# Attention, first head of each pair: the place of the products of p and v beside the two groups of transposes

**Trace summary.** How to read it: one execution, slowest core, us unless ns; L and a number is a source line. 1 busy time by engine, 2 the same in 40 slices (tenths; PEclk the granted TensorE clock), 3 DMA queues, 4 the chain that set the end, 5 groups by cost and what they waited for, 6 DMA issues and landing times.

```text
span 779.5 us, 14047 instructions
## 1 busy us (share of the span) xinstructions
PE 770.6 (99%) x4539; PEld 687.6 (88%) x4540; DVE 575.9 (74%) x944; ACT 404.0 (52%) x803; POOL 541.0 (69%) x451
## 2 busy tenths in 40 slices
PE   8999999999999999999999999999999999999997
PEld 5899999999998688888888888899999999999996
DVE  5988988988998898999873707256666766665575
ACT  7878877878887434334343443253334443332330
POOL 6898988988984244364463646598778989768742
PEclk9999999999999999999999999999999999999999
DMA  7473363364233386777774221223222224221202
GB/s 205 121 199 99 106 183 108 101 173 123 61 98 118 102 261 203 233 251 252 220 244 149 82 68 41 68 82 109 69 77 72 68 73 158 68 69 57 78 1 81
DMA packets 50495, 96.12 MB, mean 123 GB/s; under 512 B 18144, under 2 KB 20192, under 8 KB 50448
## 3 DMA queue, kind: packets, MB, share of 16 engines
q1 hardware_dynamic: 43712, 78.80, 33.6%
q0 software_dynamic: 3856, 11.33, 4.7%
q10 hardware_dynamic: 2880, 5.39, 1.9%
HBM read 82.72 MB, written 11.30 MB: 121 GB/s over the span
## 4 chain that ended last, share of the span: by engine, by line
PE 92%; issue 3%; DVE 2%; POOL 1%; DMA 1%; ACT 1%; POOLq 1%; DVEq 0%; ACTq 0%
PE bank L1985 10%; PE bank L1984 10%; PE bank L1983 10%; PE bank L2056 9%; PE bank L2016 9%; PE bank L1796 8%; PE bank L2060 4%; PE bank L2023 4%; PE bank L1759 4%; PE bank L1780 4%; PE bank L1813 4%; PE bank L1815 3%; PE bank L1837 2%; PE bank L2030 2%; PE bank L1721 2%
## 5 line engine op out<-in xcount | busy, mean ns | idle before, releaser
L966 ACT ACTIVATE pT_hi<-bank 128x384 fp32r<-128x384 f32 x192 | 87.7, 491 | 36.1 <-PE bank L1796 33.3
L1259 DVE TENSOR_TENSOR pT_lo<-bank,pT_hi 128x384 fp32r<-128x384 f32 x192 | 99.4, 548 | 9.4 <-ACT pT_hi L966 9.1
L1291 DVE TENSOR_REDUCE neg_max<-bank 128x1 f32<-128x768 f32 x96 | 91.2, 951 | 17.5 <-PE bank L1780 16.9
L799 POOL TENSOR_TENSOR xT_lo<-xT_raw,xT_hi 128x512 fp32r<-128x512 f32 x18 | 27.5, 1527 | 100.2 <-ACT xT_raw L1029 100.2
L1796 PE MATMUL bank<-ident,probs 128*128 128x128 f32 x576 | 94.1, 276 | 0.3 <-DVE pT_lo L1259 0.3
L986 ACT ACTIVATE probs<-bank,neg_max 128x768 f32<-128x768 f32 x96 | 86.8, 904 | 6.1 <-DVE neg_max L1291 5.3
L1796 PEld LDWEIGHTS bank<-ident,probs 128*128 128x128 f32 x576 | 74.8, 151 | 6.3 <-issue 0.8
L488 DVE TENSOR_TENSOR w_split<-stage,w_split 128x1024 fp32r<-128x1024 f32 x56 | 78.8, 1412 | 1.8
L2056 PE MATMUL bank<-w_split,hT_hi 128*128 (+1 forms) x304 | 77.2, 396 | 0.0
L2016 PE MATMUL bank<-w_split,xT_hi 128*128 (+1 forms) x304 | 75.4, 390 | 0.2
L2016 PEld LDWEIGHTS bank<-w_split,xT_hi 128*128 128x128 f32 x304 | 57.0, 188 | 12.6 <-issue 0.8
(11 more groups left out here) (340 smaller groups left out, 2134.6 us busy)
## 6 DMA issues: line engine op xcount, KB each, us to landing
stage<-w SPq DMA_DIRECT2D x64, 512.0 KB, 4.7
k_raw<-kT SPq DMA_DIRECT2D x32, 192.0 KB, 3.4
q_raw<-qT SPq DMA_DIRECT2D x32, 192.0 KB, 3.6
stage<-w_a SPq DMA_DIRECT2D x12, 512.0 KB, 3.3
stage<-w_b SPq DMA_DIRECT2D x12, 512.0 KB, 3.2
stage<-w_out SPq DMA_DIRECT2D x12, 512.0 KB, 3.5
sorted_y<-y_sb ACTq DMA_DIRECT2D x19, 257.0 KB, 3.5
q_pair<-qT SPq DMA_DIRECT2D x8, 384.0 KB, 4.5
```

The costliest lines, as they stand in the source:

```text
L966: act.activation(pT_hi[:, half, part * GT:(part + 1) * GT, j * P:(j + 1) * P], pT_ps[part].rearrange("p (k q) -> p k q", q=P), ACT.Copy).t ...
L1259: dve.tensor_tensor(pT_lo[dst], pT_ps[part].rearrange("p (k q) -> p k q", q=P), pT_hi[dst].bitcast(F32), ALU.subtract).then_inc(s_pl, 1)
L1291: dve.tensor_reduce(neg_max[:, qt % 2:qt % 2 + 1], scores[qt % 2][:, 0:S], AX_X, ALU.max, negate=True).then_inc(s_max, 1)
```

**Old kernel.**

| | before |
|---|---|
| median of three runs | 781.24 us |
| the profiled execution's own time | 781.25 us |
| its span in the trace | 779.5 us |
| TensorE (PE) busy | 770.6 us, 99% |
| VectorE (DVE) busy | 575.9 us, 74% |
| ScalarE (ACT) busy | 404.0 us, 52% |
| chain that ended last | PE 92%, issue 3%, DVE 2% |
| transposes, line 1796 | 94.1 us in 576 matmuls |
| low parts, line 1259 (DVE) | 99.4 us in 192 instructions |

**Reference program.**

```python
mask = q_assign[:, :, :, None] == k_assign[:, :, None, :]     # nearest centroid of each q and k row
scores = scale * np.matmul(q, k.transpose(0, 1, 3, 2))        # B=2, H=8, S=768, D=64
scores = np.where(mask, scores, -1000000000.0)
attn = np.exp(scores - np.max(scores, axis=-1, keepdims=True))
attn = attn / (np.sum(attn, axis=-1, keepdims=True) + 1e-09)
return np.matmul(attn, v)
...
x = _moe_ref(x=attn_out as rows of 512, **moe_kwargs)         # 1536 tokens, 8 experts
return _moe2_ref(x=x, **moe2_kwargs)                          # (x @ w_a) * (x @ w_b) @ w_out
```

**Modification.** In passes 2 and 5 of the first head of a pair, the two products of the first key tile are no longer made between groups A and B of the transposes. They stand at the head of the other products of the half, behind group B, as they already do in the second head of each pair. No instruction is added or left out.

```diff
-            def transpose_probs(n, slot, pT_ps=pT_ps, pp=None, first_sim=(None, None), back=None, values=None):
+            def transpose_probs(n, slot, pT_ps=pT_ps, pp=None, first_sim=(None, None), back=None):
                 pe.wait_ge(s_exp, n + 1)
                 for part, done in ((0, s_TA), (1, s_TB)):
-                    if values is not None and part == 1:
-                        probs_v(*values, (0,))
                     if not static(n) or 1 <= n < G * QT - 1:
                         pe.wait_ge(s_pl, 2 * n - 1 + part)
...
                     if before or qt >= 2:
-                        values = None
-                        if apart and qt % GT == 2:
-                            values = (g, slot, 0) if qt == QT - 1 else (g - 1, 1 - slot, 1)
                         transpose_probs(n - 2, qt % 2, pp=pp + 1, first_sim=sims_by_transposes.get(qt, (None, None)),
-                                        back=(g - 1, qt // GT) if apart and qt % GT == 1 else None, values=values)
+                                        back=(g - 1, qt // GT) if apart and qt % GT == 1 else None)
...
                     if before and qt == 2:
-                        probs_v(g - 1, 1 - slot, 1, range(1 if apart else 0, GT))
+                        probs_v(g - 1, 1 - slot, 1, range(GT))
...
                     if qt == QT - 1:
-                        probs_v(g, slot, 0, range(1 if apart else 0, GT))
+                        probs_v(g, slot, 0, range(GT))
```

**Predicted.** TensorE was taken to bound attention, VectorE close behind. Waits of 0.28 and 0.23 us less a vanished 0.07 left about 0.43 a pair, 3.0 us in seven pairs; with a little perhaps absorbed, 784.0 us, range 782.4 to 785.0.

**Outcome.** New time over old: 1.0032, so close to no change.

The changed kernel takes 783.80 us (median of 8 runs, 783.50 to 784.45) beside 781.25 us for the kernel before, also the median of 8 runs: 2.55 us more. The ratio is 1.0032, with a 95% interval of 1.0023 to 1.0041. The profiled execution took 783.95 us, with a span of 782.2 us.

The account below looks back on a forecast made before the run.

Parts of the forecast that it names:

- the one for pass 2: First head, query tile 2: group B could begin at 107.41 but must wait for VectorE's low part until 107.69, 0.28 us.
- the nothing that the prediction took for them: Passes 2 and 5 of a first head: fewer changes between transposes and products save nothing.
- 0.12 us behind the end of the low part: PE's lag behind a low part, read at 116.75: group B began at 117.15, low parts ended at 117.03.
- Pass 5: forecast 0.23 us: First head, query tile 5: group B could begin at 114.67 but must wait for VectorE's low part until 114.90.
- forecast 0.07 us for each pair: Six transposes at 116.75: their stall of 0.07 us disappears, since VectorE has work queued and PE comes later.
- to work without a pause that matters: Attention stage: TensorE hardly pauses and the chain of waits is 92% PE, so its stall likely reaches the end.
- That allowance: Over the seven pairs: a little of the 3.0 us may be absorbed by VectorE's backlog or at the end of attention.

**Why the prediction was right.**

The prediction said 784.0 us, slower, because the two products between the groups of transposes had filled the time in which TensorE would otherwise wait for VectorE. The kernel took 783.80 us beside 781.25. The mechanism is what the runs show. One term of the sum was left out, the one for pass 2 was a little too small, and that the number came within 0.2 us is in part luck.

In the words used here, a pass is TensorE's work around one query tile, six to a head, numbered 0 to 5. In a pass TensorE transposes probabilities in two groups, A and B, each into a bank of its own, and VectorE later makes the low part of each group, which is what the bank holds less ScalarE's copy of it. Pass 2 and pass 5 are those of the first head of a pair, where the change was made; seven pairs have it.

**The main cause.** Group B of the transposes may only start when VectorE has made the low part of the tile before from the same bank. In passes 1 and 4 of a first head this low part stands behind the scaling of x, and group B itself is stretched by the turn-back of the output between its transposes; so in the passes behind them it ends late. With the two products out of the way TensorE reaches group B before that, and stands still: 14 times, 3.7 us in the weight loads' waits, none of it in the kernel before; the two passes grow by 3.8 us in seven pairs, of which 1.3 come back in the second heads. With the change in pass 2 alone the kernel took 2.38 us more than before, which is nearly all of the 2.55 us of the whole change.

**That it is the wait and not the order.** With the order of transposes and products kept, but the low part made early (turn-back behind the transposes, scaling of x behind both low parts), passes 2 and 5 fell from 3.33 and 2.70 us to 3.03 and 2.50, where the kernel before has 3.02 and 2.49. With the low part of pass 4 made 0.46 us later, pass 5 grew by 0.48 us. So products in one block cost at most 0.01 us a pass in the pair shown, which is as good as the nothing that the prediction took for them.

**Pass 2: forecast 0.28 us, measured 0.32 (2.21 us in seven pairs; 0.31 in the pair shown).** The prediction let group B start 0.12 us behind the end of the low part. The trace shows 0.06 us (108.48 to 108.54). But the queue starts again slowly: from the first similarity to the transpose behind it 0.24 us passed, instead of the 0.14 that the next similarity took (108.92 to 109.06). The two errors, 0.06 too much and 0.10 too little, nearly cancel.

**Pass 5: forecast 0.23 us, measured 0.23 (1.58 us in seven pairs; 0.21 in the pair shown).** Here too group B starts 0.06 us behind the low part (116.02 to 116.08), and its three transposes then take 0.55 us instead of the 0.49 of a group that doesn't wait. The two errors cancel, for a reason: the 0.12 came from the length of a whole group that waits, in pass 0 of the second head of the kernel before (0.89 us instead of 0.82), and that length already held the slow restart. There group B started at 117.09 and not, as the prediction read, at 117.15. The three transposes of group B, after in pass 5, then before in pass 0 of the second head:

```profile
116.08 0.55 PE L1794 MATMUL bank<-ident,probs 128*128 128x128 f32 x3
```

```profile
117.09 0.55 PE L1796 MATMUL bank<-ident,probs 128*128 128x128 f32 x3
```

**What is given back: forecast 0.07 us for each pair, measured 0.19 (1.31 us in seven pairs).** The wait in pass 0 of the second head went as forecast (0.07 a pair; the six transposes took 0.82 instead of 0.89). The prediction missed another 0.80 us in pass 1 of the second head (0.13 a pair in six pairs, 0.01 in the last). It had taken TensorE to work without a pause that matters, but there TensorE had to wait for ScalarE's copy of the output before turning it back, and with TensorE later by pass 5's lag that wait is gone. The timelines of the weight loads and of ScalarE show it (before, then after; line 1837 is 1835 after):

```profile
119.10 0.70 PEld L1796 LDWEIGHTS bank<-ident,probs 128*128 128x128 f32 x6
119.90 0.74 PEld L1837 LDWEIGHTS bank<-back_w,o_T 128*128 128x128 f32 x6
...
119.28 0.48 ACT L971 ACTIVATE o_T<-bank 128x384 f32<-128x384 f32 x1
```

```profile
120.51 0.70 PEld L1794 LDWEIGHTS bank<-ident,probs 128*128 128x128 f32 x6
121.17 0.75 PEld L1835 LDWEIGHTS bank<-back_w,o_T 128*128 128x128 f32 x6
...
120.53 0.48 ACT L971 ACTIVATE o_T<-bank 128x384 f32<-128x384 f32 x1
```

From the first load of the six transposes to the first load of the turn-back it was 0.80 us, and is 0.66. That ScalarE's copy ends this wait is read from the trace (before, the copy ended at 119.76, when the load would have been due) and from the code, where the turn-back waits for nothing else; no run took the wait away alone.

So the sum was 0.28 + 0.23 - 0.07 = 0.44 us for each pair (the prediction wrote 0.43, and 3.0 in seven pairs), and came out as 0.32 + 0.23 - 0.19 = 0.36, 2.5 in seven pairs. The prediction's sum gives 784.2; the prediction named 784.0 for a little that VectorE or the end of attention might absorb. That allowance, which named no wait, stood in for the 0.8 us of the missing term, which is a wait for ScalarE.

**Why pass 5 is nearly free and pass 2 isn't.** With the change in pass 5 alone the kernel took 781.92 us beside 781.63, since the two passes behind gave 0.20 of its 0.22 us back. With the change in pass 2 alone nothing came back. The timelines of the changed kernel show why. Behind pass 5 VectorE had work queued and didn't move: from before to after, its low parts of pass 5 moved by 1.25 us (116.02 to 117.27), as much as group A of that pass did (114.34 to 115.59), while TensorE's next pass moved by 1.45 (116.05 to 117.50). ScalarE's copy of the output moved by 1.25 too (119.28 to 120.53). So TensorE came later to results that, measured from pass 5, were no later. Behind pass 2 VectorE waits for TensorE's scores in pass 3, where it had no such wait before, and moves along with it (before, then after):

```profile
110.27 0.95 DVE L1291 TENSOR_REDUCE neg_max<-bank 128x1 f32<-128x768 f32 x1
```

```profile
111.44 0.96 DVE L1291 TENSOR_REDUCE neg_max<-bank 128x1 f32<-128x768 f32 x1 [0.20 <-PE bank L1780]
```

So the waits for VectorE and ScalarE in the second head stay as they were.

The Trainium skill's page "Perfetto Trace Analysis", in the section "Optimization Strategy", says that one gap that repeats on the engine which should be saturated can mean that there isn't enough SBUF or PSUM for the next tile, for instance too few buffers. The trace agrees as far as it goes: a gap of 0.23 to 0.30 us comes back twice in each of seven heads, and what it waits for is the bank of group B. That a second bank for group B would remove it is not shown; no run tried it.

**What to carry to other kernels.**

Work that stands between two groups of one engine may be there to give another engine time: before it is moved, compare the start of what follows with the end of what that waits for, and charge the difference once for each repetition. Then follow the engine that lags to its next waits: if the engine it waits for there has work queued, the loss is given back; if that engine moves along, it isn't. Those later waits can be short and for a third engine (here 0.14 us for ScalarE), so each has to be looked up. Waits of TensorE are to be looked for at the weight loads too, as the list for matmuls may not hold them.

**What the runs showed of the hardware.**

A stall of TensorE cost more than the gap. From the end of VectorE's record to the first weight load it took 0.05 us and to its matmul 0.06 (108.48, 108.53, 108.54). Then the first similarity behind the stall held the queue for 0.24 us instead of 0.14 (108.54 to 108.78, and 108.92 to 109.06 for the next similarity), and with the low part made later the three transposes behind the stall took 0.30 us until the next product (117.33 to 117.63) instead of 0.24 (107.08 to 107.32 before). The page's busy time of PE rose from 770.6 to 772.9 us with the same instructions, while the span grew from 779.5 to 782.2; so most of the stalls are counted as busy there.
